# mLSTM, gated MLP and routed experts on one core: the first expert tile's gather, turn, result and store at other places in the queues

## The edit

Four things move, and nothing is added or taken away but warming matmuls.

- GpSimd: at tile 9 `gated_low(11)` comes before `gather(0)`. The waits for the stores of the first six tiles, which the gather needs, move to tile 7.
- TensorE: `turn_x(0)` comes after the last counts; in its old place stands one warming matmul, and behind it two in place of one.
- VectorE: `result(0)` comes in the step of tile 1, behind the low part of tile 2's rows and ahead of `w2_low(1, 0)`; it stood at the head of the step of tile 2.
- GpSimd: `scatter(0)` comes at the end of the step of tile 1, ahead of gather(4); it stood behind `w1_low(2, 3)` in the step of tile 2.

```diff
@@ GpSimd, loop over n_ from NC + 1 to NTT - 1
                 sums(n_)
+                if n_ + 2 < NTT:
+                    gated_low(n_ + 2)
                 if n_ == NTT - 3:
+                    pool.wait_ge(r_lead, LEAD_AT)
+                    gather(0)
+                if n_ == NC + 1:
                     for t in range(NX2):
                         pool.wait_ge(d_x2[t], 16 * len(range(t, NC, NX2)))
-                    pool.wait_ge(r_lead, LEAD_AT)
-                    gather(0)
-                if n_ + 2 < NTT:
-                    gated_low(n_ + 2)
@@ GpSimd, tile_step(j)
                 w1_low(j, 3)
-                if j == 2:
-                    scatter(j - 2)
                 if j + 1 < NT3:
                     w1_low(j + 1, 0)
                     w1_low(j + 1, 1)
+                if j == 1:
+                    scatter(0)
@@ VectorE, tile_step(j)
-                if j >= 2:
+                if j > 2:
                     result(j - 2)
...
                     x_low(j + 1)
+                if j == 1:
+                    result(0)
                 e = expert(dve, j)
                 w2_low(j, e, 0)
@@ TensorE, the last counts
             source(NTT - 1)
-            turn_x(0)
+            warm(1, unit, 3)
             pe.wait_ge(r_oh, nth(NTT - 1))
...
             counts(MOST, NTT)
+            turn_x(0)
...
-            warm(1, unit, 3)
+            warm(2, unit, 3)
             pe.wait_ge(d_w12[0], 32)
             pe.wait_ge(x2_sb, NTT)
             pe.wait_ge(m_xh, 1)
             lead_up(0, 0)
```

## The program it belongs to

```
# 1. mLSTM with stabilised gates, step by step in the reference
C = f_stab * C + i_stab * v k^T;  n = f_stab * n + i_stab * k
y = sigmoid(o_gate) * (C q) / max(|n q|, 1)
# 2. gated MLP with spatial mixing
h = relu(x @ w_in); u, v = halves(h); v_n = normalised v
x = (u * (w_spatial @ v_n + b_spatial)) @ w_out
# 3. eight experts, one per token
logits = x @ w_gate; local = sigmoid(x @ w_local)
e = argmax(logits) if s == 0 or local < 0.5 else the expert of the token before
out = softmax(logits)[e] * (relu(x @ w1[e]) @ w2[e])
```

## Where the time went without the edit

| | us |
|---|---|
| median of 3 runs | 364.68 (364.14, 364.68, 367.84) |
| the profiled execution's own time | 365.78 |
| its span, first to last instruction | 364.0 |
| TensorE busy | 350.9 (96%) |
| VectorE busy | 276.5 (76%) |
| ScalarE busy | 203.1 (56%) |
| GpSimd busy | 185.5 (51%) |
| mean granted TensorE clock | 0.989 |

### Its profile

How to read it: one execution, slowest core, us unless ns; L and a number is a source line. 1 busy time by engine, 2 the same in 40 slices (tenths; PEclk the granted TensorE clock), 3 DMA queues, 4 the chain that set the end, 5 groups by cost and what they waited for, 6 DMA issues and landing times.

```text
span 364.0 us, 7252 instructions
## 1 busy us (share of the span) xinstructions
PE 350.9 (96%) x2370; PEld 302.4 (83%) x2370; DVE 276.5 (76%) x534; ACT 203.1 (56%) x449; POOL 185.5 (51%) x208
## 2 busy tenths in 40 slices
PE   8989999999999999999999979998999999999994
PEld 4878999999999899999999854566888888888883
DVE  4699876878878799536175786598888889888883
ACT  3686564654545491115211334486887877778771
POOL 4677555371704403223121352686777777777752
PEclk9999999999999999999999987999999999999999
DMA  8999559592924046001499385599442222122110
GB/s 114 232 186 243 127 139 166 141 164 78 219 70 149 0 159 246 0 23 43 127 372 368 95 297 151 152 287 389 115 132 76 75 69 67 55 72 62 40 41 19
DMA packets 71656, 50.59 MB, mean 139 GB/s; under 512 B 52714, under 2 KB 63243, under 8 KB 71612
## 3 DMA queue, kind: packets, MB, share of 16 engines
q1 hardware_dynamic: 68166, 41.28, 43.9%
q0 software_dynamic: 1808, 5.31, 4.7%
q10 hardware_dynamic: 1638, 3.46, 2.6%
HBM read 45.66 MB, written 4.87 MB: 139 GB/s over the span
## 4 chain that ended last, share of the span: by engine, by line
PE 85%; DVE 5%; issue 3%; POOL 2%; ACT 2%; DMA 1%; ACTq 0%; POOLq 0%; DVEq 0%
PE psum L1798 13%; PE psum L2003 12%; PE psum L1968 10%; PE psum L1676 7%; PE psum L1665 6%; PE psum L1629 5%; PE psum L1887 5%; PE psum L1980 4%; PE psum L1619 4%; PE psum L1988 3%; PE psum L1641 3%; PE psum L1648 2%; PE psum L2025 1%; PE psum L1922 1%; POOL late L740 1%
## 5 line engine op out<-in xcount | busy, mean ns | idle before, releaser
L740 POOL TENSOR_TENSOR late<-w1m,late 128x512 fp32r<-128x512 f32 x44 | 57.3, 1315 | 19.9 <-ACT late L1038 19.6
L1511 DVE TENSOR_TENSOR late<-arena,late 128x640 fp32r<-128x640 f32 x56 | 53.9, 982 | 7.7 <-ACT late L1049 6.0
L1798 PE MATMUL psum<-halves 128*128 128x384 f32 x288 | 54.5, 340 | 0.0
L1798 PEld LDWEIGHTS psum<-halves 128*128 128x128 f32 x288 | 49.3, 188 | 0.1
L1968 PE MATMUL psum<-late 128*128 128x512 f32 x168 | 46.6, 407 | 1.9 <-POOL late L740 0.9
L1038 ACT ACTIVATE late<-w1m 128x512 fp32r x58 | 36.4, 631 | 20.6 <-PE psum L1968 17.8
L2003 PE MATMUL psum<-late,xt_high_low 128*128 128x320 f32 x260 | 47.2, 313 | 0.0
L1049 ACT ACTIVATE late<-arena 128x640 fp32r x56 | 41.1, 738 | 5.7 <-PE psum L2003 2.5
L2003 PEld LDWEIGHTS psum<-late,xt_high_low 128*128 128x128 f32 x260 | 39.8, 188 | 0.0
L1968 PEld LDWEIGHTS psum<-late 128*128 128x128 f32 x168 | 29.6, 188 | 9.4 <-POOL late L740 2.9
L1399 DVE TENSOR_TENSOR early<-psum,arena 128x384 f32<-128x384 f32 x16 | 8.9, 556 | 25.7 <-PE psum L1798 25.6
(11 more groups left out here) (302 smaller groups left out, 731.1 us busy)
## 6 DMA issues: line engine op xcount, KB each, us to landing
arena<-in_moe_w_dram SPq DMA_DIRECT2D x8, 1280.0 KB, 10.1
w1m<-in_moe_w_dram SPq DMA_DIRECT2D x8, 1024.0 KB, 9.8
early<-m_rows SPq DMA_DIRECT2D x10, 512.0 KB, 4.8
w_rest<-in_moe_w_dram SPq DMA_DIRECT2D x40, 128.0 KB, 2.9
arena<-in_moe_w_spatial_dram ACTq DMA_DIRECT2D x6, 384.0 KB, 3.9
x_rows<-early SPq DMA_DIRECT2D x12, 192.0 KB, 2.0
heads<-in_q_dram SPq DMA_DIRECT2D x12, 160.0 KB, 4.7
heads<-in_k_dram SPq DMA_DIRECT2D x12, 160.0 KB, 4.6
```

What stands on the lines that cost most here:

```text
L740: g.tensor_tensor(w1l[k % 2], w1m[:, ds(e * 2 * FF + k % 2 * FF + k // 2 * 512, 512)], w1h[k % 2].bitcast(fp32), ALU.subtract).then_inc(m_ ...
L1511: V.tensor_tensor(w2l[:, i * QW:(i + 1) * QW], w2s[:, ds(e * NFT * DM + i * QW, QW)], w2h[:, i * QW:(i + 1) * QW].bitcast(fp32), ALU.subtr ...
L1798: last = T.matmul(PS[n % 4][:, 0:HALF], v_[s_][:, dt * P:(dt + 1) * P], w_[half][:, s_ * HALF:(s_ + 1) * HALF], start=s_ == 0 and i == 0, ...
```

## A guess before measuring

TensorE carries 85% of the chain, so only its gaps and half-speed stretches count. From the profiled 365.78 us, 2.95 (earlier invert) and 1.6 (expert tiles) were subtracted, giving 361.2, range 359.8 to 363.9.

## On the chip

Faster: a run takes 0.83% less time than it did.

The changed kernel takes 361.88 us (median of 20 runs, 360.49 to 363.77), the one before 364.94 (20 runs, 363.63 to 367.84): a ratio of 0.9917, 95% interval 0.9895 to 0.9938. The forecast was 361.2 in 359.8 to 363.9. The profiled execution has a span of 361.0 against 364.0.

A forecast was written before the change was run, and what follows sets the result against it.

The forecast's parts named there:

- Part 1: GpSimd's gated_low(11) ahead of gather(0): line 1386 no longer held, TensorE at 213.46 instead of 215.09, gain 1.63 us.
- Line 1383's short hold: VectorE, numbered 1382 before the change: waits from 211.83 until gated_low(11) ends at 212.18, and ends at 212.35.
- The rival that the gather holds such an operation too: VectorE's line 1386 held to the gather's end: gain only 0.5 there, clock drops as before, 364.1 us; chance 0.13.
- Part 2: TensorE's turn_x(0) behind the last counts: counts 0.2 to 0.8 sooner, the new order covers the gather's landing.
- the gather's landing: gather(0) lands at 217.1 to 217.7, taken as 217.5; turn_x(0) on TensorE waits 0.7 for it.
- 1.3 beyond part 1: TensorE's invert at 221.25 instead of 224.20, at full clock: gain 2.95 in all, 1.3 of it past the first 1.63.
- The clock: Weak term on TensorE: a drop while lead_up runs costs 1.5, leaving a gain of 1.45 in place of 2.95.
- The likeliest case, full clock through `lead_up`: TensorE keeps full clock from 215 to 223, lead_up(0, ..) under 2 us: 361.2 us, chance 0.37.
- Part 3: result(0) on VectorE and scatter(0) on GpSimd a tile sooner: gain 1.8 gross, 1.6 net, in expert tiles 2 and 3.
- one wait for GpSimd's `w1_low`: TensorE's hole between 251.14 and 253.71 ended by w1_low(3, 3); closing it gains 1.8 gross.
- Its cost at tile 2: w1_low(2, 3) behind scatter(0) makes TensorE continue 0.2 later, where it already waits 0.51; bounds 0 and 1.3.
- The sum: Whole kernel: profiled 365.78 less 2.95 and 1.6 gives 361.2; the median's 1.1 us offset not subtracted.

The follow-up runs named there:

- the gather alone: The kernel before with gated_low(11) behind keep(10) on GpSimd, so only the gather stands beside line 1386: ratio 1.0, 0.9979 to 1.002.
- part 1 alone: The kernel before with only gated_low(11) moved ahead of gather(0): ratio 0.998, 0.995 to 1.0011.
- the gap warmed: The kernel before with eight warming matmuls in the 2 us gap ahead of the numbering of tile 10: ratio 0.9997, 0.9975 to 1.0018.
- part 3 alone: The kernel before with only result(0) and scatter(0) a tile sooner: ratio 0.9945, 0.9915 to 0.9976.
- parts 2 and 3 together: The changed kernel with gather(0) ahead of gated_low(11) again: ratio 1.0008 to the kernel before, 0.9974 to 1.0042.

## Review

### Why the prediction was right

**Part 1, the mechanism.** Right in its main step: TensorE's gap was VectorE's line 1386, held by GpSimd's subtract. Forecast 1.63 sooner, measured 1.76 (4.47 to 2.71). Line 1383's short hold was forecast too (0.39, from 213.18 to 213.57). The rival that the gather holds such an operation too (364.1, chance 0.13) was wrong for the operations at stake: the gather alone let two of them pass, at 0.41 and at 0.62 us into it. The row it came from stays unexplained. Line 1466 takes 0.42 or 0.43 in every profile and always stands at 0.62 or 0.63 into gather(1), so no run shows what it takes without a gather.

**Part 2.** The counts came 0.8 sooner as forecast, and the order did cover the gather's landing (4.56 us; forecast 5.2, with a wait of 0.7 that was 0.26). But as a term of its own it is 0.2 us in the trace: without it `lead_up` starts sooner and VectorE's `low_digit` is last, with it TensorE's own queue is last. The forecast of 1.3 beyond part 1 is real (1.33 of the 3.09 to invert), and comes from the clock and from source(11) sooner, which part 1 brings with the old order as well (invert at 10.36 in part 1 alone). I had given it to the wrong edit.

**The clock.** The likeliest case, full clock through `lead_up`, came true in all seven profiles that have part 1 and the warming matmuls. What the forecast missed is how it varies in the kernel before: after the same gap of 2 us four executions show 6.83, 3.41, 3.41 and no time at half clock in this stretch. The profiled execution of before was at the bad end, and it is the one that the forecast priced.

**Part 3.** Forecast 1.6, measured 1.73 (26.92 to 25.19), and the same with and without the other parts (25.21). The hole was taken for one wait for GpSimd's `w1_low`; it was two, 0.50 for VectorE and 0.63 for GpSimd, and the earlier result(1) ends both. Its cost at tile 2 was forecast as 0.2 more waiting; the wait is 0.47 where it was 0.51, so it was 0, but it was worth 0.7 to remove. The size depends on the landing of the store: in the five kernels without part 3 scatter(0) lands after 7.9, 7.9, 7.7, 7.2 and 6.8 us, and the tiles take 26.93, 26.92, 26.68, 26.21 and 25.79. With part 3 they take 25.2 whether it lands after 4.5 us or 7.0. So the gain is 0.6 to 1.7.

**The sum.** Between the two profiles the three intervals give 3.09 + 1.73 = 4.8, forecast 4.55. The medians give 3.1. That 361.2 came within 0.7 us of 361.88 is partly luck, for two errors cancel: 4.55 is the gain of the profiled execution and not of an ordinary one, and it was subtracted from the profiled 365.78 and not from a median. From the 364.94 that the runs of before gave, it would have made 360.4, 1.5 too low.

The term that was too large for the median is the clock. The profile of before lost 2.2 us to it (invert at 13.51, against 11.33 with the gap warmed). In the timed runs of before those at 0.998 or more have a median of 363.82 where those at 0.991 to 0.993 have 364.66 (one chip, 7 and 14 runs), and 364.41 where those have 364.32 (another, 6 and 15 runs). By that, an estimate, an ordinary run of before loses 0 to 0.8 us to the clock.

The end of the span takes 0.6 us more in the profile of the changed kernel, since the last result waits for the store before it. The change isn't the cause: two profiles without part 3 have that wait as well (0.2 and 0.7 us beyond 1.08), and three with it have none.

By the timed ratios part 3 alone has 2.0 of the 3.1 us, and part 1 alone 0.7, within its noise, while the forecast gave 2.95 of 4.55 to parts 1 and 2. The interval of part 3 alone overlaps that of the whole change. So part 1's 3.15 us to `invert` are shown in the trace, and its share of the median is not.

**Open.** Part 1 alone brings `invert` as early as the whole change does and yet wins only 0.7 us in time, and parts 2 and 3 together are no faster than before while part 3 alone is. Single profiles can't settle this, since untouched code ahead of the change starts up to 4 us apart in them. Part of that has a cause in the traces: the three latest sums of tile 9 (212.44, 213.67 and 214.45) stand in the three profiles whose clock was at half for 3.41 us somewhere ahead of the change (from 24.5, 64.0 and 84.7 us on), and the other eleven start between 210.47 and 211.97. What makes the clock fall there in some executions was not tested.

### What to carry to other kernels

When a tiny operation of VectorE takes microseconds, look at GpSimd's row beside it and at what is queued behind: put GpSimd's subtract where VectorE has only matmul results to read or nothing to do, and the gather where VectorE works. A store whose buffer is awaited belongs as early in its queue as its data allow. A gather that nobody needs for a long time belongs behind the low part that TensorE waits for (0.7 us at tile 2). Take a stretch at half clock out of the profile's gain before you promise it to the median, and keep matmuls in a thin stretch even when its gap is closed. Look at the clock row ahead of your change too, before you compare two spans.

### What the hardware did that was not expected

- A gather on GpSimd did not hold VectorE: 0.17 us at 0.41 into it, 0.16 at 0.62. With a subtract directly behind the gather VectorE was held from 0.83 us ahead of the subtract's recorded start, 2.14 us in all. The Trainium skill ("SBUF — State Buffer", the shared port pair) has GpSimd and VectorE's two-port forms exclude each other for a whole instruction; the trace agrees for the subtract and not for the gather, as far as these two operations reach into it.
- After the same 2 us gap the granted clock fell for 6.83 us, for 3.41, or not at all. With the gap closed and the warming matmuls gone it fell too, with no wait of TensorE over 0.68 us ahead of it.
- In three of 14 profiles the clock stood at half for 3.41 us in untouched code ahead of the change, and these have the three latest starts of the sum of tile 9.
- The first store of 160 KB by token number took 4.5 to 7.9 us to land while weights were loading, and gather(0) 4.4 to 5.6. In the old order of the queues 1.1 us more of landing (6.8 to 7.9) cost 1.1 us in the tiles; in the new order the landing cost nothing.
